# Constant TensorE products at the start, a routing product on GpSimd, and an earlier transpose of the second expert item

### What is the reference?

```python
# attention: 2 batches, 8 heads, 768 tokens, head size 64, 16 centroids per head
q_assign = argmax(q_n @ c_n.T); k_assign = argmax(k_n @ c_n.T)      # normalised
scores = where(q_assign == k_assign, q @ k.T / 8, -1e9)
x = softmax(scores) @ v                    # -> 1536 tokens x 512
# experts: 8, each 512 -> 1024 -> 512
e_idx = argmax(x @ w_gate)
for e in range(8):
    mask = e_idx == e
    out[mask] = gate_w * sigmoid(x @ w_output_gate)[e] * (relu(x[mask] @ w1[e]) @ w2[e])
# feed-forward: 512 -> 2048 -> 512
h = out @ w_in
g = where(h >= 1, h, where(h <= -1, 0, (h + 1) ** 2 / 4))
return g @ w_out
```

### What was edited?

At three places of the start TensorE multiplies the constant tile `ones` by itself, 128 x 512 columns each time, into PSUM bank 3, whose content nobody reads: 11 products as soon as the constants are there, 11 ahead of the transposes of the first one-hots, 9 between them and the first scores. In routing, GpSimd and no longer VectorE forms `r_token`; TensorE adds both halves of the token number into the same columns with 24 matmuls where it had 12 of twice the width, and VectorE copies the sum out in one step where it had a copy and an addition. The rows of the second expert item are transposed between the two halves of the first item's hidden layer, ScalarE takes its steps in that order, and the raw weights of unit 1 for chunk 2 are fetched after the first gather has landed (chunk 3, as before, after the second). `r_slot` has another address.

```diff
 CL_PH = 4
 ZEROS = NT // 2
+IDLE_BANK = 3
+WARM = (11, 11, 9)
 LAST_DOWNS = ((14, (0, 1, 2)), (15, (0,)), (14, (3,)), (15, (1, 2, 3)))
 PIECES = 4
...
         rank_ps = ps[:, 5, 0:NT * E].rearrange("p (t e) -> p t e", e=E)
         count_ps = ps[:, 4, 0:E]
-        order_ps = ps[:, 7, 0:2 * NT].rearrange("p (a t) -> p a t", a=2)
+        order_ps = ps[:, 7, 0:NT]
         field_ps = ps[:, 7, 0:4 * NT].rearrange("p (a t) -> p a t", a=4)
...
             for unit in range(1, UNITS):
                 for c in range(CPU):
-                    if unit == 1 and c == CPU - 1:
-                        sp.wait_ge(gathered[1], 16)
+                    if unit == 1 and c >= CPU // 2:
+                        sp.wait_ge(gathered[c - CPU // 2], 16)
                     load_raw(unit, c)
...
                     load_hi(0, 1)
 
+            pool.wait_ge(token_split, 2)
+            pool.wait_ge(r_step, R_SLOTS)
+            pool.tensor_tensor(r_token[:], r_tile[:].unsqueeze(2).broadcast_to([P, NT, 2, NT]),
+                               token_hl[:].rearrange("p a t -> p t a").unsqueeze(3).broadcast_to([P, NT, 2, NT]),
+                               ALU.mult).then_inc(token_done, 1)
             pool.wait_ge(norm_done, 2 * BH)
             pool.wait_ge(x_kept, 16 * 4)
...
                     .then_inc(xth_done, 1)
 
-            def relu(i, first):
-                for n in range(2):
+            def relu(i, first, banks=range(2)):
+                for n in banks:
                     act.wait_ge(h_done, 2 * i + n + 1)
                     if n == 0 and not first:
...
             act.wait_ge(r_step, R_TABLE)
             copy_rows(1, 1)
+            relu(0, True, (0,))
+            evac_xt(1, 1)
             cast_high(2)
-            relu(0, True)
+            relu(0, True, (1,))
             copy_rows(2, 0)
-            evac_xt(1, 1)
             cast_high(3)
             item(0, 0, 0, True, 3)
...
             chain(dve.tensor_tensor(r_tile[:], tile.unsqueeze(2).broadcast_to([P, NT, NT]),
                                     tile_no.unsqueeze(1).broadcast_to([P, NT, NT]), ALU.is_equal))
-            chain(dve.tensor_tensor(r_token[:], r_tile[:].unsqueeze(2).broadcast_to([P, NT, 2, NT]),
-                                    token_hl[:].rearrange("p a t -> p t a").unsqueeze(3).broadcast_to([P, NT, 2, NT]),
-                                    ALU.mult))
             assert step[0] == R_SLOTS
             for g in range(3):
...
             assert step[0] == R_DIFF
             dve.wait_ge(order_done, 1)
-            chain(dve.tensor_copy(rest, order_ps[:, 0]))
-            chain(dve.tensor_tensor(order_u[:], order_ps[:, 1], rest, ALU.add))
+            chain(dve.tensor_copy(order_u[:], order_ps))
             assert step[0] == R_ORDER
...
             mm = nc.tensor.matmul
             tr = nc.tensor.transpose
+            def warm(n):
+
+                for _ in range(n):
+                    mm(ps[:, IDLE_BANK, :], ones[:], ones[:].unsqueeze(1).broadcast_to([P, BANK // P, P]), start=True, stop=True)
+
             pe.wait_ge(const_pool, 11)
+            warm(WARM[0])
             pe.wait_ge(cen_d, 11)
             for j, a in enumerate((0, 2)):
...
                 operands(1, b, (opa_done, b + 1), bank=FIRST_BANKS[1][b])
             cluster_rows(0)
+            warm(WARM[1])
             onehots(0, None)
+            warm(WARM[2])
             scores(0, 0, 0, True)
             scores(0, 1, 0, True)
...
 
 
+            pe.wait_ge(token_done, 1)
             for c in range(NT):
                 if c % 4 == 0:
                     pe.wait_ge(r_step, R_SLOTS + c // 4 + 1)
-                last = mm(ps[:, 7, 0:2 * NT], r_slot[:, c, :], r_token[:, c].rearrange("p a t -> p (a t)"),
-                          start=(c == 0), stop=(c == NT - 1))
+                for a in range(2):
+                    last = mm(ps[:, 7, 0:NT], r_slot[:, c, :], r_token[:, c, a, :],
+                              start=(c == 0 and a == 0), stop=(c == NT - 1 and a == 1))
             last.then_inc(order_done, 1)
...
                     pe.wait_ge(relu_done, 2 * i)
                 for n in range(F // BANK):
+                    if first and n == 1:
+                        item_xt(1, 1, 0, False)
                     for k in range(KC):
                         w = k * F + n * BANK
...
             hidden(0, 0, True)
             field_rows()
-            item_xt(1, 1, 0, False)
             item(0, 0, 0, True, 3)
             item(1, 1, 0, False, 3)
```

More of the change, by code:

```diff
@@ L167, in build @@
     gates = place("gates", [P, H, 2 * E], F32, small)
-    slot_at = [max(small[0], late + (2 * DM + 2 * KC * P) * 4)]
     glog_h = place("glog_h", [P, QT, B, H, 2 * E], F32, small)
@@ L182, in build @@
     hot_s = place("hot_s", [P, E], BF16, routing)
-    r_slot = place("r_slot", [P, NT, P], BF16, slot_at)
+    r_slot = place("r_slot", [P, NT, P], BF16, routing)
     assert max(small[0], routing[0]) <= nc.sbuf_usable_end, (small[0], routing[0])
@@ L191, in build @@
     assert moe[0] <= nc.sbuf_usable_end
+    assert routing[0] <= moe[0]
     kept = [max(moe[0], small[0])]
@@ L244, in build @@
         x_kept, order_done = sem("x_kept"), sem("order_done")
-        token_split, y_zero_a, y_zero_p = sem("token_split"), sem("y_zero_a"), sem("y_zero_p")
+        token_done, token_split, y_zero_a, y_zero_p = sem("token_done"), sem("token_split"), sem("y_zero_a"), sem("y_zero_p")
         w_ready, slot_free = sem("w_ready"), sem("slot_free")
@@ L1488 @@
 R_COUNT = 9
[L1489 to L1494, removed]
+R_SLOTS = 15
+R_DIFF = 19
+R_ORDER = 20
+R_TABLE = 29
+R_FIELD = 42
+R_LAST = 45
 _INS = ['q', 'k', 'v', 'centroids', 'moe_w_gate', 'moe_w_output_gate', 'moe_w1', 'moe_w2', 'moe2_w_in',
```

### Where does the old version spend its time?

The page is one execution under the profiler, slowest core; times in us unless marked ns, Lnnn a source line. Parts: engine busy times, 40 slices in busy tenths (PEclk is TensorE's granted clock), DMA queues, the critical chain, the costliest instruction groups (busy, mean ns, idle before and its releaser), DMA issues.

```text
span 852.0 us, 13649 instructions
## 1 busy us (share of the span) xinstructions
PE 801.8 (94%) x4327; PEld 678.9 (80%) x4328; DVE 434.8 (51%) x767; ACT 398.1 (47%) x787; POOL 345.9 (41%) x342
## 2 busy tenths in 40 slices
PE   4999999999999965999999999999999999999994
PEld 3888888888888854888888888877888888888883
DVE  3777777777777886222122212234445444554442
ACT  3888888888888746222232223212223322332222
POOL 6335554445552106768866857765000100010001
PEclk9999999999999996999999999999999999999998
DMA  4334533323310228689958859674000100010001
GB/s 106 97 106 120 160 95 95 95 58 95 106 46 18 75 67 286 211 293 351 338 200 291 300 197 332 260 241 154 2 0 1 50 1 0 1 50 1 0 1 49
DMA packets 45427, 105.42 MB, mean 124 GB/s; under 512 B 5200, under 2 KB 12880, under 8 KB 44368
## 3 DMA queue, kind: packets, MB, share of 16 engines
q1 hardware_dynamic: 29584, 60.92, 22.1%
q0 software_dynamic: 15808, 44.04, 15.5%
HBM read 92.37 MB, written 6.29 MB: 116 GB/s over the span
## 4 chain that ended last, share of the span: by engine, by line
PE 82%; ACT 8%; issue 4%; DVE 4%; DMA 0%; POOL 0%; ACTq 0%; DVEq 0%; POOLq 0%
PE ps L1458 15%; PE ps L1445 15%; PE ps L1384 13%; PE ps L1404 12%; PE ps L1217 6%; PE ps L1203 3%; PE ps L1233 3%; PE ps L1204 3%; PE ps L1231 3%; ACT qk_t L585 2%; PE ps L1158 2%; PE ps L1394 2%; ACT prob L596 2%; ACT p_t L622 2%; PE ps L1245 2%
## 5 line engine op out<-in xcount | busy, mean ns | idle before, releaser
L392 POOL TENSOR_TENSOR weights<-raw_w,weights 128x2048 fp32r<-128x2048 f32 x34 | 157.1, 4624 | 50.2 <-DMA weights<-in_moe_w 36.0
L1458 PE MATMUL ps<-weights,g_t 128*128 128x512 f32 x576 | 141.2, 394 | 2.5 <-DVE g_t L1130 2.5
L1445 PE MATMUL ps<-y_t,weights 128*128 128x512 f32 x576 | 139.4, 391 | 0.0
L1458 PEld LDWEIGHTS ps<-weights,g_t 128*128 128x128 f32 x576 | 107.3, 188 | 27.3 <-DVE g_t L1130 4.2
L1445 PEld LDWEIGHTS ps<-y_t,weights 128*128 128x128 f32 x576 | 108.1, 188 | 23.9
L899 DVE TENSOR_TENSOR p_t<-ps,p_t 128x384 fp32r<-128x384 f32 x192 | 99.1, 552 | 44.1 <-ACT p_t L622 42.7
L1384 PE MATMUL ps<-weights,x_t 128*128 x456 | 110.7, 399 | 2.8 <-DVE x_t L1063 1.7
L1404 PE MATMUL ps<-weights,h_t 128*128 x456 | 109.6, 396 | 1.7 <-issue 1.7
L558 POOL DMA_INDIRECT out<-y_sb,order_u x12 | 11.8, 982 | 241.9 <-ACT y_sb L768 240.1
L752 ACT ACTIVATE ps<-g_a,half 128x512 f32<-128x512 f32 x48 | 33.2, 692 | 149.7 <-DVE g_b L1125 149.7
L1384 PEld LDWEIGHTS ps<-weights,x_t 128*128 128x128 f32 x456 | 85.3, 190 | 21.1 <-issue 3.5
(11 more groups left out here) (175 smaller groups left out, 1066.1 us busy)
## 6 DMA issues: line engine op xcount, KB each, us to landing
raw_w<-in_moe_w SPq DMA_DIRECT2D x32, 1024.0 KB, 5.6
weights<-in_moe_w POOLq DMA_DIRECT2D x28, 1024.0 KB, 9.1
qk_t<-qk_t SPq DMA_DIRECT2D x32, 192.0 KB, 2.6
raw_w<-in_moe_w_in SPq DMA_DIRECT2D x4, 1024.0 KB, 5.9
weights<-in_moe_w_in POOLq DMA_DIRECT2D x4, 1024.0 KB, 8.7
raw_w<-in_moe_w_out SPq DMA_DIRECT2D x4, 1024.0 KB, 8.2
weights<-in_moe_w_out POOLq DMA_DIRECT2D x4, 1024.0 KB, 11.9
raw<-in_q SPq DMA_DIRECT2D x16, 192.0 KB, 2.8
```

The lines of the kernel that those rows point to most:

```text
L392: pool.tensor_tensor(weights[:, unit % 2, 1, c * CHUNK:(c + 1) * CHUNK], low_chunk(unit, c), high_chunk(unit, c).bitcast(F32), ALU.subtrac ...
L1445: last = mm(ps[:, 4 + n % 2, :], wi[:, a, k, f * P:(f + 1) * P], y_ts[g % 2][:, b, k, :], start=(k == 0 and j == 0), stop=(k == KC - 1 and ...
L1458: last = mm(ps[:, t, :], g_t[:, n % 2, a, t * P:(t + 1) * P], wo[:, b, f, :], start=(f == 0 and j == 0), stop=(f == FC2 - 1 and j == 2))
```

### How long did it take before?

| what | value |
|---|---|
| median of 3 runs | 855.03 us (854.67 to 855.89) |
| profiled execution | 853.71 us, span 852.0 us |
| TensorE busy | 801.8 us (94%) |
| VectorE busy | 434.8 us (51%) |
| ScalarE busy | 398.1 us (47%) |
| GpSimd busy | 345.9 us (41%) |
| share of TensorE in the chain that ended last | 82% |
| mean granted TensorE clock | 0.982 |

### Did it help?

| | before | after |
|---|---|---|
| median, all runs beside each other | 852.91 us (11 runs) | 850.62 us (11 runs) |
| profiled execution | 853.71 us, span 852.0 us | 850.05 us, span 848.1 us |
| mean granted TensorE clock | 0.982 | 0.986 |

What follows compares the result with a forecast made beforehand. TensorE was taken to pace most of the kernel, except the start's serial chain and routing's VectorE chain, where the change acts. 3.1 + 0.45 + 0.8 = 4.35 us gave 850.7 us, between 849.3 and 852.4 us.

Steps and rivals of the forecast that it cites:

- The start, 3.1 us forecast: Serial chain through all engines at the kernel's start: with the clock up at 8 us, 3.1 us come off and stay off.
- That the blocks in the gaps fit: Start: the first block fits TensorE's wait from 2.95 to 7.5 us, the others idle times of 2.38 and 2 us.
- The rival: Start: constant products at low clock overrun gaps by 2.3 and 1.8 us, late cast costs 1.5 us: 857.5 us; slower 0.03.
- That the kernel before starts at the low clock until 25 us: Start: matmuls run at half speed, 1.2 GHz, until about 25 us; four cluster products take 1.65 us, later 0.97 us.
- their 0.15 us: Start: the one-hots take about 0.15 us less with the clock up, one part of the 3.1 us.
- Routing, 0.45 us forecast: Routing: token product off VectorE's chain 0.47 us, one evacuation less 0.18 us, more order matmuls give back 0.2 us; net 0.45 us.
- First items, 0.8 us forecast: Before the second item's hidden layer: earlier transposes remove a 1.08 us wait; counted as 0.8 us for cast and later weights.
- The later fetch of chunk 2: First items: weights for the high cast ahead of the second ReLU are fetched later, a reason to count only 0.8 us.

### Why the prediction hit the time and missed the gain

The forecast was 850.7 us (849.3 to 852.4), from a kernel at 855.03 us, so a gain of 4.35 us or 0.51%, and at the least 2.6 us. Measured were 850.62 us, and beside it 852.91 us for the kernel before: 2.3 us between the medians, a ratio of 0.9955 (0.9938 to 0.9972), which is a gain of 0.45%, and 3.9 us between the spans of the two traces. The gain is smaller than forecast by all three, by the ratio only a little. That the time was hit all the same is luck: the starting figure was 2.1 us too high and the gain, taken between the medians, 2.1 us too high as well.

The step that failed is the reading of the kernel before, that its start runs at the low clock until 25 us. It was read from one execution and taken for all, and it carries the largest term of the sum, 3.1 us. The runs show a start that differs from execution to execution, so that this term is 1.5 us against one trace and 3.1 us against another.

The main cause of the gain was named rightly: constant products bring TensorE to its full clock sooner in the serial chain at the start, and keep it there. That makes 3.1 of the 3.9 us between the two traces. With all constant products taken out and the rest of the change kept, the median was 853.57 us, 2.95 us more, and the fastest run (851.46 us) was slower than the slowest of the changed kernel (851.10 us). With the constant products added to the kernel before and nothing else, the median was 851.56 us beside 853.96 us, 2.4 us less, though the ratio is not clear of noise (0.9987, 0.9964 to 1.0009). The constant products take away scatter too: the changed kernel's runs lie within 1.1 us, those without the constant products within 3.2 us, and the 28 of the kernel before within 6.9 us.

**The start, 3.1 us forecast.** In the pair of traces it came out to a tenth. From the first transposes to head 0's cluster products 0.9 us were forecast; it took 3.35 us before and 2.47 us after. From there to head 1's cluster products 2.2 us were forecast; it took 14.32 and 12.12 us. The lead of 3.08 us there was still 3.12 us at the last head: the whole head pipeline hangs on its start. The Trainium skill's page "TensorE: Matmul & The Clock Gate", Part 1, says that "the default state is throttled, and activity releases the throttle"; by that rule, the trace agrees: the first eleven constant products took 0.44 us each and the next eleven 0.23 us.

**That the blocks in the gaps fit.** Right. The first block, at the low clock, ended as the centroids became ready (the first transposes start at 7.67 us, before at 7.64 us), and the two others, at the high clock, took 2.54 and 2.10 us in gaps of 2.38 and 2.06 us. They are needed: with the first block alone the granted clock fell to 0.50 by 16 us, and head 0's to head 1's cluster products took 12.83 us and not 12.12 us. The rival, that the blocks run at the low clock in the gaps and overrun them by 2.3 and 1.8 us, did not come about. Its price was also added up wrongly: its three costs make 5.6 us, and 857.5 us comes out only if 3.1 us are won elsewhere, where it said little.

**That the kernel before starts at the low clock until 25 us.** This is the step that failed. In a run without constant products, whose start is the same as that of the kernel before, the clock had risen ahead of the first cluster products (0.97 us for four, not 1.65 us), and head 1's cluster products came at 24.18 us and not at 25.76 us. So the start is worth 1.5 to 3.1 us as two traces show. Not even the trace that it was read from is at the low clock throughout: the folds from 14.2 us on took 421 ns in the middle and 275 ns, as after the change, in the last, the one-hots at 17.74 us took the 0.55 us of the high level, and so their 0.15 us were not to be had; the clock fell again between 18 and 19 us. The untraced runs point the same way. Their mean granted clock splits 24 of the 28 runs of the kernel before into twelve at 0.982 (median 852.3 us) and twelve at 0.986 (median 854.6 us), and a start without the early rise, and so without the fall behind it, would explain both numbers of the second group; that is a reading, not a test. The Trainium skill's page "TensorE: Matmul & The Clock Gate" says, in Part 1, that the point of the transition varies from run to run, by 500 ns either way. The two traces agree that it varies and show more: it came at about 15 us in one and ahead of 11.36 us in the other, with the same instructions ahead of it. The starting figure shared the fault: 855.03 us was the median of three runs, eight later ones have 852.6 us.

**Routing, 0.45 us forecast, 0.21 us measured.** In the pair of traces this term was off by the largest share. It took for granted that GpSimd can finish the token product beside VectorE's slot comparisons at no cost to them. GpSimd's product took 1.14 us, and one of VectorE's comparisons beside it took 1.08 us where it takes 0.70 us alone. With the product put back on VectorE all three comparisons took 0.70 us and the token numbers came only 0.11 us later, and the kernel took 850.46 us. The single evacuation saved 0.20 us and the narrower, more numerous products cost 0.10 us. The Trainium skill's "GPSIMD Engine Reference", section 1, lists the SBUF interfaces as shared with VectorE, with contention where VectorE's instruction has two SBUF inputs. The slot comparison is such an instruction, and the trace agrees in that the second comparison lost 0.38 us beside the product; the first, which had started 0.11 us ahead of the product, lost nothing.

**First items, 0.8 us forecast, 0.54 us in the pair of traces.** The mechanism was right: the wait of 1.08 us for the second item's rows is gone, and the cast ahead of the second ReLU holds TensorE up for 0.38 us. The size was right too once the clock is taken out. That stretch begins at the low clock, and the rise came 2.9 us into it before and 3.2 us after. Between two runs with 3.9 us at the low clock, one with the rows transposed early and one with the old order, the difference was 0.78 us (9.74 and 10.52 us).

**The later fetch of chunk 2.** The forecast saw only a risk in it, and it cuts both ways. With the early fetch restored the first gather was ready 6.00 us after the token numbers and not 4.76 us in the one trace taken, and the kernel took 852.28 us, with all its ten runs slower than those of the changed kernel. Two other kernels that fetch early show 4.74 us, so what makes the gather late is not shown. With the late fetch chunk 3 comes later as well, and ScalarE casts it ahead of the first item's evacuation: it waited 1.98 us in the changed kernel, which TensorE did not feel, and 4.03 us in the run without constant products, where TensorE stood 1.94 us.

**Left open.** Whether the runs of the kernel before with a mean clock of 0.986 do start as supposed, since each kernel was traced once; what the runs over 856 us wait for, which only kernels with the early fetch have (12 of 78, and none of 47 with the late fetch); and whether a later cast of chunk 3 would take the remaining risk away. The parts do not add up either: taking out the constant products costs 2.95 us, the late fetch 1.7 us and the new order of the first items 1.7 us between medians, more than the whole gain, and these kernels were not all timed beside the changed one.

### What carries over to other kernels?

Where a kernel begins with a serial chain through several engines, TensorE can be kept busy with products of constants during its waits: put a block where the engine waits anyway, size it by the clock level that it will run at, and fill the gaps behind it too, as the first block's effect was partly lost in gaps of 2.4 and 2 us. Moving a small step to an idle engine is worth its own time less what it slows beside it: look at the durations of the neighbours that run at the same time. And before a forecast rests on a clock level in one trace, ask whether another execution of the same instructions shows the same: where runs list their mean granted clock, two groups of it with two groups of times are a sign that they don't. Three runs are too few for a starting figure where the runs scatter by more than the gain.

### What did the runs show of the hardware that was not expected?

- The granted clock reads 1.00 from the beginning of the span to the first fall, although the matmuls of 11 to 13 us took 1.65 us for four in one trace and 0.97 us in another. In the first of them the durations show a rise at about 15 us that the column does not. Ahead of the first recorded fall only durations tell.
- The clock's rise moves from execution to execution: in the first hidden layer it came between 2.9 and 5.4 us after its start, which alone moved the layer's end by 1.2 us (10.00 and 11.24 us for the same order of instructions).
- In one trace the only products ahead of the rise were transposes, two of the centroids and twelve in 2.65 us, and the products behind them ran at the high level.
- GpSimd's and VectorE's work can slow each other. Beside GpSimd's product of 1.14 us one of two comparisons grew from 0.70 to 1.08 us. A gather's issue takes 0.95 us, and 2.99 us where VectorE subtracts weights at the same time, as in these rows of the kernel before's timeline:

```profile
333.05 2.29 DVE L1055 TENSOR_TENSOR weights<-raw_w,weights 128x2048 fp32r<-128x2048 f32 x1
333.17 2.99 POOL L520 DMA_INDIRECT xs<-x_rows,order_u  x1 [0.31 <-issue]
```
